# One kernel, four rearrangements: first tile first, split copies, later key sums, halved last chunk

### What does this kernel compute?

```python
    k_sum = k.reshape(B, H, nb, block, D).max(axis=3)          # block = 32
    v_sum = v.reshape(B, H, nb, block, D).mean(axis=3)
    scores_l = scale * np.matmul(q, k.transpose(0, 1, 3, 2))   # only |i - j| < 16 counts
    scores_s = scale * np.einsum('bhsd,bhnd->bhsn', q, k_sum) + np.log(block)
    scores_all = np.concatenate([np.where(mask_l, scores_l, -1e9), scores_s], axis=-1)
    a = np.exp(scores_all - np.max(scores_all, axis=-1, keepdims=True))
    a = a / (np.sum(a, axis=-1, keepdims=True) + 1e-09)
    x = np.matmul(a, np.concatenate([v, v_sum], axis=2))
...
    h = np.maximum(x[mask] @ w1[e], 0.0)                       # tokens whose argmax is expert e
    out[mask] = gate_w[mask, None] * (h @ w2[e])
...
    h = x @ w_in
    sp = np.where(h > 20.0, h, np.log1p(np.exp(np.minimum(h, 20.0))))
    return (h * np.tanh(sp)) @ w_out
```

### What was edited?

At the start, ScalarE takes one of the two copies of odd heads' keys that VectorE made, and no longer clears `v_side1`, which GpSimd does later. The block maxima and means go to the first tile's place alone at first, and to the other tiles' places later (the means by GpSimd). Two small DMAs bring the first tile's following rows straight from the input. The second tile's queries are turned after the first tile's probabilities and copied by VectorE; its first scores come after the first tile's value products. In the steps that carry keys, VectorE takes the block maxima one step later, TensorE puts the logits ahead of the queries and the odd keys behind the last value products. In the MLP, ScalarE copies all four row tiles of a block's output, a block's last chunk goes through the activation in two halves of 256 tokens, and the last two chunks' products are ordered by row tile.

```diff
         def keep_means(copy, odd, b, at):
 
             r0 = odd * HALF + 2 * WINDOW
             src = bank[r0:r0 + NSUM, at, 0:HG * D].rearrange("p (c d) -> p c d", c=NPAIR)
-            return copy(v_side[b][r0:r0 + NSUM, :, :, odd * D:(odd + 1) * D],
-                        src.unsqueeze(1).broadcast_to([NSUM, T, NPAIR, D]))
+            return copy(v_side[b][r0:r0 + NSUM, 0, :, odd * D:(odd + 1) * D], src)
...
             load_queries(0)
+            sp.wait_ge(s["side_zeroed0"], 1)
+            for a in range(2):
+                sp.dma_start(v_side0[a * HALF:a * HALF + WINDOW, 0, :, a * D:(a + 1) * D],
+                             v_pairs[0, a, 1, 0:WINDOW]).then_inc(s["vside_first"], 16)
             for g in range(T):
                 load_values(g)
...
             def spread_sums(b):
 
                 pool.wait_ge(s["sums_made"], (b + 1) * KB)
-                keep_sums(g.tensor_copy, AFTER, b).then_inc(s["sums_spread"], 1)
+                if b == 0:
+                    keep_sums(g.tensor_copy, AFTER, b, 0, 1).then_inc(s["sums_spread"], 1)
+                keep_sums(g.tensor_copy, AFTER, b, 1 if b == 0 else 0, T).then_inc(s["sums_spread"], 1)
...
+            def spread_means(b):
+
+                pool.wait_ge(s["before_made"], 4)
+                pool.wait_ge(s["sums_spread"], b + 2)
+                pool.wait_ge(s["vsum_copied"], b + 1)
+                pool.wait_ge(s["vsum_copied_dve"], b + 1)
+                for odd in range(2):
+                    r0 = odd * HALF + 2 * WINDOW
+                    mean = v_side[b][r0:r0 + NSUM, :, :, odd * D:(odd + 1) * D]
+                    g.tensor_copy(mean[:, 1:T], mean[:, 0:1].broadcast_to([NSUM, T - 1, NPAIR, D])).then_inc(s["vsum_spread"], 1)
+                    pool.wait_ge(s["vsum_spread"], 2 * b + odd + 1)
+
+            spread_means(0)
+            g.memset(v_side1[:, :], 0.0).then_inc(s["side_zeroed1"], 1)
+
             for m in range(KB, NKT):
                 sides(m)
             spread_sums(1)
+            spread_means(1)
...
             transpose_q(0)
             pe.wait_ge(s["means_made"], 4)
-            value_means(0, OB, range(0, 4))
+            value_means(0, OB, range(0, 2))
 
             pe.wait_ge(s["edge_zeroed"], 8)
             pe.wait_ge(s["sides_copied"], 4 * KB)
...
             pe.wait_ge(s["sums_spread_act"], 1)
             score(0, 0)
             score(0, 1)
-            value_means(0, OB, range(4, T))
+            value_means(0, OB, range(2, T))
             pe.wait_ge(s["qT_copied"], 1)
-            transpose_q(1)
             pe.wait_ge(s["probs_padded"], 1)
...
                 turn_probs(i, 0)
-                if more >= 1:
+                if is_first:
+                    transpose_q(1)
+                elif more >= 1:
                     score(i + 1, 0)
                 if i == EARLY + 1:
                     rank_first(i)
...
                 if is_first:
                     pe.wait_ge(s["vsum_copied"], 1)
                     pe.wait_ge(s["vsum_copied_dve"], 1)
+                    pe.wait_ge(s["vside_first"], 32)
+                if i == 1:
+                    pe.wait_ge(s["vsum_spread"], 2)
                     pe.wait_ge(s["vside_loaded0"], 64)
+                if i == T + 1:
+                    pe.wait_ge(s["vsum_spread"], 4)
                 weigh_values(i, 0)
+                if is_first:
+                    pe.wait_ge(s["sums_spread"], 2)
+                    pe.wait_ge(s["sums_spread_act"], 2)
+                    score(1, 0)
                 if not is_first:
                     if keys_before is not None:
-                        pe.wait_ge(s["kT_copied_dve"], 2 * keys_before)
+                        pe.wait_ge(s["kT_copied_dve"], copies_by_dve(keys_before - 1))
                     if means_before:
                         pe.wait_ge(s["vsum_copied"], 2)
                         pe.wait_ge(s["vsum_copied_dve"], 2)
...
                     pe.wait_ge(s["first_rows_kept"], 1)
                 if more >= 1:
                     score(i + 1, 1)
+                if not is_first:
+
+                    pe.wait_ge(s["scores_made"], 2 * i + 3 if more >= 1 else 2 * i + 1)
+                    logit(i - 1)
                 if more >= 2:
                     if m is not None:
-                        pe.wait_ge(s["kT_copied"], 2 * m + 2)
+                        pe.wait_ge(s["kT_copied"], copies_by_act(m))
                     elif not is_first:
 
                         pe.wait_ge(s["x_made"], i)
                     transpose_q(i + 2)
-                if not is_first:
-
-                    pe.wait_ge(s["scores_made"], 2 * i + 3 if more >= 1 else 2 * i + 1)
-                    logit(i - 1)
-                if m is not None:
-                    pe.wait_ge(s["qT_copied"], i + 3)
-                    turn_keys(m, 1, TBK)
                 if more == 0:
                     pe.wait_ge(s["x_made"], G - 1)
                     turn_first()
                 weigh_values(i, 1)
+                if m is not None:
+                    pe.wait_ge(s["qT_copied"], i + 3)
+                    turn_keys(m, 1, TBK)
 
             tile_step(0, is_first=True)
...
-            for f in range(F2C - LAG, F2C - 1):
-                output(NTB - 1, f)
-
-            f = F2C - 1
-            pe.wait_ge(s["g_lo"], F2C * NTB)
-            for t in range(SUB):
+            def finish_rows(f, t, last_f=False):
+
                 for k, (gp, wp) in enumerate(SPLIT_PRODUCTS):
                     last = pe.matmul(bank[:, OUT0 + t, :], g_split[:, f % 2, gp, t * P:(t + 1) * P], w_split(f)[:, wp, 1, :],
-                                     start=False, stop=(k == 2))
-                last.then_inc(s["last_rows_psum"], 1)
+                                     start=False, stop=(last_f and k == 2))
+                return last
+
+            output(NTB - 1, F2C - 3)
+            pe.wait_ge(s["g_hi"], F2C * NTB - 1)
+            pe.wait_ge(s["g_lo"], F2C * NTB - 1)
+            for t in range(2):
+                finish_rows(F2C - 2, t)
+            pe.wait_ge(s["half_lo"], NTB)
+            for t in range(2):
+                finish_rows(F2C - 1, t, True).then_inc(s["last_rows_psum"], 1)
+            for t in range(2, SUB):
+                finish_rows(F2C - 2, t)
+                if t == 2:
+                    pe.wait_ge(s["g_lo"], F2C * NTB)
+                finish_rows(F2C - 1, t, True).then_inc(s["last_rows_psum"], 1)
...
                 keep_even_keys(m, 2 * m)
+                act.wait_ge(s["kT_odd_psum"], m + 1)
+                keep_keys(a.copy, 1, 0, m, 2 * m + 1).then_inc(s["kT_copied"], 1)
...
             keep_q(0)
-            act.wait_ge(s["twos_made"], 1)
-            a.activation(v_side1[:, :].rearrange("p g c n -> p (g c n)"), twos[:, 0:1].broadcast_to([P, T * NPAIR * P]), ACT.Copy,
-                         scale=0.0).then_inc(s["side_zeroed1"], 1)
             spread_sums(0)
             exponents(0, 0)
             keep_even_means(0, 6)
-            keep_q(1)
...
+            def exps_half(b, h):
+                act.wait_ge(s["hid_psum"], F2C * b + F2C)
+                a.activation(act_e[:, 1, half(h)], bank[:, HIDDEN_BANKS[3], half(h)], ACT.Exp).then_inc(s["hid_exp" if h else "half_exp"], 1)
...
                 act.wait_ge(s["rows_free"], b + 1)
-                for t in range(SUB // 2):
-                    a.copy(o_rows[:, t, :], bank[:, t, :]).then_inc(s["out_by_act"], 1)
+                for t in range(SUB):
+                    a.copy(o_rows[:, t, :], bank[:, t, :]).then_inc(s["out_low" if t < SUB // 2 else "out_high"], 1)
...
+            def last_chunk(b):
+                for h in range(2):
+                    exps_half(b, h)
+                for h in range(2):
+                    reciprocal_half(b, h)
+                high_g(b, F2C - 2)
+
+            last_chunk(0)
             with act.Fori(1, NTB) as b:
-                for f in range(F2C):
+                for f in range(F2C - 1):
                     exps(b, f)
-                    reciprocal(b, f)
-                    high_g(*((b, f - 1) if f >= 1 else (b - 1, F2C - 1)))
                     if f == LAG - 1:
                         keep_rows(b - 1)
-            high_g(NTB - 1, F2C - 1)
+                    reciprocal(b, f)
+                    if f >= 1:
+                        high_g(b, f - 1)
+                    else:
+                        high_half(b - 1, 0)
+                        high_half(b - 1, 1)
+                last_chunk(b)
+            for h in range(2):
+                high_half(NTB - 1, h)
...
             def keep_odd_keys(m, at):
                 dve.wait_ge(s["kT_odd_psum"], m + 1)
-                for two in range(2):
+                for two in range(1 if m < KB else 0, 2):
                     keep_keys(d.tensor_copy, 1, two, m, at).then_inc(s["kT_copied_dve"], 1)
 
             def sum_keys(m):
 
-                dve.wait_ge(s["kT_copied"], 2 * m + 2)
-                dve.wait_ge(s["kT_copied_dve"], 2 * m + 2)
...
```

(181 more changed lines are left out.)

11 lines of the change are left out of this document (7 added, 4 removed).

### Where does the old version spend its time?

One profiled execution on the slowest core, in us unless ns is written; L12 is line 12 of the kernel. 1 busy time (PEld: TensorE's weight loads), 2 busy tenths in 40 slices (PEclk: granted clock), 3 DMA queues, 4 the chain that ended last, 5 costly groups with the idle time before them and its releaser, 6 DMA issues.

```text
span 570.8 us, 9148 instructions
## 1 busy us (share of the span) xinstructions
PE 542.7 (95%) x2950; PEld 437.5 (77%) x2951; DVE 393.4 (69%) x893; ACT 300.5 (53%) x594; POOL 67.2 (12%) x142
## 2 busy tenths in 40 slices
PE   4798999999999999999999999998999999999994
PEld 3577688865888888888877777786888888888883
DVE  6877767878211229611179999999778778887782
ACT  4676677774323339633276656555444445444441
POOL 5100100003433310000400000000300000300002
PEclk9899999999999999999999999999999999999998
DMA  9981422571440008100203323100100000100001
GB/s 195 190 187 46 99 58 70 194 280 48 178 154 19 19 21 315 32 18 18 92 2 110 100 85 98 50 1 1 75 0 1 0 1 0 73 0 0 0 0 75
DMA packets 57630, 41.47 MB, mean 73 GB/s; under 512 B 33408, under 2 KB 47744, under 8 KB 57600
## 3 DMA queue, kind: packets, MB, share of 16 engines
q1 hardware_dynamic: 52912, 34.23, 21.1%
q0 software_dynamic: 2464, 6.83, 3.6%
q10 hardware_dynamic: 2224, 0.04, 0.2%
HBM read 38.32 MB, written 6.30 MB: 78 GB/s over the span
## 4 chain that ended last, share of the span: by engine, by line
PE 71%; DVE 16%; ACT 6%; issue 3%; DMA 2%; POOL 1%; POOLq 0%; ACTq 0%; DVEq 0%; SPq 0%
PE bank L1023 15%; PE bank L1009 14%; PE bank L975 11%; PE bank L955 11%; PE bank L649 5%; DVE w_split_all L1716 3%; PE bank L732 2%; PE bank L700 2%; ACT act_l L1246 2%; DVE act_r L1703 2%; DVE g_split L1729 2%; DVE act_e L1697 2%; ACT act_l L1248 2%; PE bank L750 2%; PE bank L726 2%
## 5 line engine op out<-in xcount | busy, mean ns | idle before, releaser
L1023 PE MATMUL bank<-w_split_all,g_split 128*128 128x512 f32 x564 | 138.9, 396 | 2.1 <-ACT w_raw L1263 1.6
L1009 PE MATMUL bank<-yT,w_split_all 128*128 (+1 forms) x576 | 138.7, 390 | 0.8 <-DVE w_split_all L1716 0.8
L1023 PEld LDWEIGHTS bank<-w_split_all,g_split 128*128 128x128 f32 x564 | 105.6, 189 | 29.1 <-ACT g_split L1256 5.1
L1009 PEld LDWEIGHTS bank<-yT,w_split_all 128*128 128x128 f32 x576 | 108.2, 188 | 23.9 <-issue 1.2
L1657 DVE TENSOR_TENSOR hT_slot<-bank,hT_slot 128x512 fp32r<-128x512 f32 x24 | 16.5, 687 | 92.9 <-ACT hT_slot L1201 92.9
L1246 ACT ACTIVATE act_l<-act_e,twos 128x512 f32<-128x512 f32 x48 | 34.8, 725 | 73.2 <-DVE act_e L1697 73.2
L975 PE MATMUL bank<-e_split,hT_slot 128*128 128x512 f32 x288 | 68.5, 393 | 0.0
L955 PE MATMUL bank<-e_split,xT_slot 128*128 128x512 f32 x288 | 67.4, 390 | 0.0
L955 PEld LDWEIGHTS bank<-e_split,xT_slot 128*128 128x128 f32 x288 | 54.0, 188 | 11.2
L975 PEld LDWEIGHTS bank<-e_split,hT_slot 128*128 128x128 f32 x288 | 53.2, 188 | 10.5
L1240 ACT ACTIVATE act_e<-bank 128x512 f32<-128x512 f32 x48 | 28.6, 596 | 47.8 <-PE bank L1009 47.8
(11 more groups left out here) (253 smaller groups left out, 743.6 us busy)
## 6 DMA issues: line engine op xcount, KB each, us to landing
e_raw<-in_moe_w_dram SPq DMA_DIRECT2D x32, 512.0 KB
w_raw<-in_moe_w_in_dram SPq DMA_DIRECT2D x16, 256.0 KB, 2.7
w_raw<-in_moe_w_out_dram SPq DMA_DIRECT2D x16, 256.0 KB, 3.0
k_raw<-in_k_dram SPq DMA_DIRECT2D x6, 512.0 KB, 6.6
q_raw<-in_q_dram SPq DMA_DIRECT2D x12, 256.0 KB, 3.2
v_tile<-in_v_dram SPq DMA_DIRECT2D x12, 256.0 KB, 5.3
x_store<-x_tile SPq DMA_DIRECT2D x12, 256.0 KB, 3.4
v_side<-v_tile SPq DMA_DIRECT2D x8, 80.0 KB, 3.3
```

Of the source, the lines that this page charges most:

```text
L1009: last = pe.matmul(bank[:, HIDDEN_BANKS[f % 4], :], w_split(f)[:, wp, 0, c * P:(c + 1) * P], yT[:, yp, c, bass.ds(b * TB, TB)], start=(c = ...
L1023: last = pe.matmul(bank[:, OUT0 + t, :], g_split[:, f % 2, gp, t * P:(t + 1) * P], w_split(f)[:, wp, 1, :], start=(f == 0 and gp == 0 and ...
```

### How long did it take before?

| what | before |
|---|---|
| time, median of 3 runs | 572.66 us (570.16 to 572.8) |
| the profiled execution: time, span | 572.6 us, 570.8 us |
| TensorE busy | 542.7 us, 95% of the span |
| VectorE busy | 393.4 us, 69% |
| ScalarE busy | 300.5 us, 53% |
| GpSimd busy | 67.2 us, 12% |
| chain that ended last | TensorE 71%, VectorE 16%, ScalarE 6%, issue 3%, DMA 2%, GpSimd 1% |
| the longest wait of TensorE in all | 6.3 us, for the first keys |

### Did it help?

The edit saved 0.51% of the run time.

| | before | new kernel |
|---|---|---|
| time, median | 570.42 us (570.16 to 572.8, 8 runs) | 568.17 us (567.76 to 569.49, 8 runs) |
| ratio to before, 95% interval | 1 | 0.9949 [0.9932, 0.9966] |
| profiled execution: time, span | 572.6 us, 570.8 us | 568.82 us, 566.8 us |

The kernel became faster by 0.5%: the interval reaches from 0.3 to 0.7%, on both sides of the half per cent at which the forecast's chances were split. The profiled execution of before, at a mean granted clock of 0.990, is among its longer ones: of 13 executions that ran beside the experiments, those at 0.989 or 0.990 took 572.57 to 573.14 us, and those at 0.996 or 0.997 took 570.35 to 570.58. So the two spans differ by 4.0 us, the medians by 2.25 us, and the interval allows 1.9 to 3.9 us.

What follows compares the result with a forecast made beforehand. TensorE was taken to bound the long middle, experts and MLP, with gains only at the two ends and in a few steps between: 3.0 + 1.9 + 1.4 = 6.3 us less, giving 566.4 us, between 563.5 and 570.2 us.

Steps and rivals of the forecast that it cites:

- the forecast's chances: Whole kernel: faster by over 0.5% 0.80, within 0.5% 0.14, slower by over 0.5% 0.06.
- the sum: Whole kernel: 3.0 us at the start, 1.9 in the key steps and 1.4 at the end, 6.3 us less.
- the way it could end slower: MLP block boundaries: ScalarE's wait and halved chunk starve TensorE 3 us or more each, key steps gain nothing; about 576 us.
- The start: Attention's beginning: key copies shared with ScalarE, means and maxima spread to one place at first; 3 us less in all.
- the first scores: Start: one key copy moved to ScalarE and a spread to one tile let them begin 2.6 us sooner than 17.27 us.
- VectorE's copy of the means: Start, ahead of the first side copy: one place to fill cuts the 1.76 us spread by about 1.5 us.
- The steps with keys: Three attention steps: block maxima, 1.28 us, leave the chain; half counted, 0.64 us each, 1.9 us less.
- The end: Last stores: with last chunks ordered by row tile, the first tile needs six products fewer ahead of it; 1.4 us less.

### Why the prediction held in time and failed in its parts

The prediction was 566.4 us with 563.5 to 570.2; measured was 568.17, faster as forecast, by less than half of the 6.3 us that the sum gave. That the total is near is in part luck. The sum was taken off 572.66 us, the median of three executions, where eight gave 570.42, from which the same 6.3 us would have led to 564.1; and the main cause of the gain is one that the sum did not have.

- **The main cause of the gain is the copies of the output rows at the first block boundary of the MLP.** With these copies alone changed (ScalarE makes all four, ahead of its reciprocal), the kernel before went from 571.48 to 569.15 us (ratio 0.9955 [0.9938, 0.9972]), most of the whole change's 0.9949. In the profile before, TensorE stood 1.62 us for ScalarE's copies, and after that wait its granted clock was 0.60 over 4 us, which cost an estimated 1.6 us more; hidden to hidden products took 9.08 us there and 5.44 us with the copies early. The prediction had this change only as the way it could end slower, ScalarE waiting ahead of its reciprocal. No row showed that price, and the wait that the copies remove stands in the trace of before, 1.6 us of TensorE for `w_raw` from ScalarE. `w_raw` is the buffer of raw weights and, under another name, that of the output rows; the trace shows only the first name.
- **The start, put at 3.0 us less, cost 2.2 us in the traces.** That is against the profiled execution of before; against two other traces with the old start it cost 1.45 and 1.85 us. The steps that were summed came near: the first scores started 2.19 us sooner (2.6 forecast), and VectorE's copy of the means took 0.43 us in place of 1.76 (1.5 less forecast). The side products of the first tile came 4.70 us sooner, in part because the first scores before ran at a low clock (2.82 us in place of 1.52). The step that failed is the silent one, that GpSimd could take the clearing of a side tile (2.66 us) and the spread of the means (2.56 us) for nothing because it was idle. VectorE's casts from one SBUF tile to another stood still while GpSimd worked, 2.73 us for one of 0.23, and ended within 0.1 us of GpSimd's instruction. With the clearing moved to VectorE's idle first microseconds the kernel took 564.31 us, 3.9 us less, and that cast was back at 0.23 us.
- The Trainium skill states the rule: by its page "SBUF — State Buffer", section "Who interferes with whom", GpSimd and VectorE share a pair of SBUF ports as an exclusive lock, held for a whole instruction, and copies and casts between SBUF tiles can take it. The traces agree: in the new kernel the cast of 0.23 us took 2.73 beside GpSimd's clearing, while a copy out of PSUM during GpSimd's copies of the means took 0.68 us, no longer than a key copy of the same length (0.69).
- **The wait was paid twice, the second time in clock.** After TensorE had been busy only 1.75 of 4 us, its granted clock was 0.50 in the next 4 us and 0.68 in the 4 after that. The stretch from the second tile's first transposes to the next keys took 6.20 us; with the clearing moved away and the clock at 1.00 it took 4.16. The prediction had no term for this. The old start has one such stretch of 4 us in each of its three traces (0.57, 0.57 and 0.61), and with the clearing moved there is none.
- **The steps with keys, put at 1.9 us less, gave about 0.7.** From the first keys of tile 1 to the second batch's means it took 32.59 us before and 31.88 after. The maxima did leave the chain, as forecast; but the queries' turn moved behind the logits, and ScalarE's exponents (1.84 us), which follow the queries' copy, became what the next step waits for: 0.28 us a step in place of 0.64.
- **The end, put at 1.4 us less, gave 1.47.** The row-wise order and the halved chunk, which were not tested apart, bring the first store closer to the last hidden products, 11.89 us in place of 13.36; with the old start and the whole new MLP the kernel took 567.73 us, 1.42 us less than with the row copies alone. Here the forecast held in place and size.
- **The new attention part and the old one end level, but only because of the clearing.** With the attention as before and the MLP as in the new kernel, 567.73 us stand against 568.17; whether this small difference is real stays open. With the clearing moved off GpSimd, 564.31 us, the new attention part is worth 3.4 us of the 4.9 (3.0 + 1.9) that the sum had for it. Open as well is why the row copies alone gave 1.6 to 3.5 us by the interval where the one trace of before has a gap of 3.6 us: an execution in which the clock did not fall at the boundary would gain less, and no trace of one was kept.

### What carries over to other kernels?

A wait of the bounding engine is looked up by the tile's memory and by the line that releases it, not by the tile's name alone, and first of all where two blocks of a loop meet. Work that is moved to an idle GpSimd isn't free while VectorE copies or casts between SBUF tiles: ask what VectorE does in those microseconds, and put clearings where VectorE itself stands idle. Where the rows show TensorE's clock fall behind a wait, as here at the start and at the block boundary, the slower work after it belongs to the price of that wait. A baseline's median wants more than three executions when the gain looked for is about 1%.

### What did the runs show of the hardware that was not expected?

GpSimd's lock on VectorE is seen instruction by instruction. In the new kernel the two copies of the means took 1.25 us each, from 20.42 and from 21.73 us. A first cast (0.28 us) ended at 21.77, just behind the first copy, and the next cast took 1.21 us and ended at 23.02, just behind the second; the clearing followed from 23.04, and the third cast took 2.73 us and ended behind it. As read here, one waiting cast gets through at each end of a GpSimd instruction; that is seen in this order of instructions alone. Clearing a tile of 128 x 3072 took 2.66 us on GpSimd and 2.62 us on VectorE, and VectorE's clearing, at 4.78 to 7.40 us, did not hold up the first key copy, which started at 7.71 us against 7.81 in the new kernel.

With logits and queries swapped, the two take TensorE a little longer in the steps without keys: 1.47 us (0.99 + 0.48) in the order logits first, and 1.39 us (0.59 + 0.80) with the queries first. What this is worth in the kernel's time was not tested.
